# Two transform tables fetched by one transfer after the second attention pass

### Which function is being tuned?

```python
def _attn_ref(r, k, v, w, u):
    ...
    for t in range(S):
        kt, vt, rt, wt = (k[:, :, t], v[:, :, t], r[:, :, t], w[:, :, t])
        cur = np.einsum('bhd,bhe->bhde', u[None] * kt, vt)
        y[:, :, t] = np.einsum('bhd,bhde->bhe', rt, state + cur)
        state = wt[:, :, :, None] * state + np.einsum('bhd,bhe->bhde', kt, vt)
    return y.astype(np.float32)

def _moe_ref(x, w_ch1, w_ch2):
    X = np.fft.fft(x, axis=1)
    X = np.fft.fft(X, axis=2)
    mixed = np.real(X).astype(np.float32)
    u = x + mixed
    ...
    ch = np.maximum(un @ w_ch1, 0.0) @ w_ch2
    return (u + ch).astype(np.float32)
```

### What does the change do?

The two tables become one tile `TAB`, in the same place and of the same size, and `TABH` and `TABL` are views of it. The two transfers of the first pass go; one transfer of the same bytes is issued by GpSimd behind the last level of the second pass, ahead of its wait for the first output and its transfer of `W1H`. TensorE waits for one transfer in place of two.

```diff
-        TABH, TABL = sb("TABH", [P, TABLE], F32R), sb("TABL", [P, TABLE], F32R)
+        TAB = sb("TAB", [P, 2, TABLE], F32R)
+        TABH, TABL = TAB[:, 0, :], TAB[:, 1, :]
...
-                if lev == 1:
-                    for dst, src in ((TABH, dft[0]), (TABL, dft[1])):
-                        pool.dma_start(dst[:, :], src).then_inc(s_tab, 16)
 
             for lev in range(NLEV):
                 for q in range(2, 4):
                     level(q, lev)
 
+            pool.dma_start(TAB[:, :, :], dft.rearrange("x p n -> p x n")).then_inc(s_tab, 16)
             pool.wait_ge(s_y, 1)
             pool.dma_start(W1H[:, :], w1).then_inc(s_cast_w1, 16)
...
             def transform(b):
                 if b == 0:
-                    pe.wait_ge(s_tab, 2 * 16)
+                    pe.wait_ge(s_tab, 16)
                     pe.wait_ge(s_x, LANES)
```

### What does the profiler show before the change?

The page is one execution under the profiler, slowest core; times in us unless marked ns, Lnnn a source line. Parts: engine busy times, 40 slices in busy tenths (PEclk is TensorE's granted clock), DMA queues, the critical chain, the costliest instruction groups (busy, mean ns, idle before and its releaser), DMA issues.

```text
span 421.8 us, 10448 instructions
## 1 busy us (share of the span) xinstructions
PE 394.1 (93%) x4324; PEld 373.8 (89%) x4324; DVE 263.4 (62%) x523; ACT 169.8 (40%) x349; POOL 151.3 (36%) x165
## 2 busy tenths in 40 slices
PE   2666879999999999999999999999999999999997
PEld 1665778889899989999999999999899999899996
DVE  5987689999545674446553533215796862796762
ACT  4788455666141754113341121112663221564210
POOL 2999432989503561002000207771035010025000
PEclk9999999999999999999999999999999999999999
DMA  8990337564334000000042575530000002000002
GB/s 282 419 406 31 104 125 265 216 178 149 107 141 143 2 2 2 2 2 2 2 169 61 181 320 126 140 108 2 0 2 1 2 19 95 0 0 2 0 20 93
DMA packets 13080, 41.36 MB, mean 98 GB/s; under 512 B 1512, under 2 KB 5610, under 8 KB 12266
## 3 DMA queue, kind: packets, MB, share of 16 engines
q1 hardware_dynamic: 9648, 24.16, 17.3%
q0 software_dynamic: 1008, 13.01, 7.9%
q10 hardware_dynamic: 2378, 3.54, 2.4%
HBM read 37.16 MB, written 4.72 MB: 99 GB/s over the span
## 4 chain that ended last, share of the span: by engine, by line
PE 83%; POOL 5%; DVE 5%; issue 3%; ACT 2%; DMA 1%; SPq 0%; POOLq 0%; DVEq 0%; ACTq 0%
PE PS L1338 23%; PE PS L1340 22%; PE PS L1339 22%; PE PS L1366 4%; POOL R L508 3%; PE PS L1422 3%; DMA R<-r_dram 1%; POOL WP L493 1%; DVE TF L1017 1%; DVE ST L1008 1%; PE PS L1400 1%; PE PS L1433 1%; DVE AT L990 1%; PE PS L1545 1%; PE PS L1538 1%
## 5 line engine op out<-in xcount | busy, mean ns | idle before, releaser
L1160 DVE SCALAR_TENSOR_TENSOR HL<-PS,HH 128x384 fp32r<-128x384 f32 x48 | 26.8, 558 | 77.7 <-ACT HH L823 77.7
L823 ACT ACTIVATE HH<-PS 128x384 fp32r<-128x384 f32 x48 | 23.6, 492 | 90.7 <-PE PS L1340 90.7
L1338 PE MATMUL PS<-W2H,HH 128*128 128x384 f32 x144 | 49.7, 345 | 0.0
L1340 PE MATMUL PS<-W2H,HL 128*128 128x384 f32 x144 | 48.2, 335 | 0.0
L1339 PE MATMUL PS<-W2L,HH 128*128 128x384 f32 x144 | 48.2, 334 | 0.0
L1338 PE MATMUL PS<-UTH,W1H 128*128 128x384 f32 x138 | 47.7, 346 | 0.0
L1340 PE MATMUL PS<-UTH,W1L 128*128 128x384 f32 x138 | 46.2, 335 | 0.0
L1339 PE MATMUL PS<-UTL,W1H 128*128 128x384 f32 x138 | 46.1, 334 | 0.0
L508 POOL TENSOR_TENSOR R<-R,WP 128x384 f32<-128x384 f32 x40 | 40.2, 1007 | 9.5 <-ACT UK L685 5.0
L973 DVE TENSOR_TENSOR KW<-KW,WP 128x384 f32<-128x384 f32 x40 | 33.1, 828 | 8.9 <-PE PS L1366 8.4
L1340 PE MATMUL PS<-SGH,ZL 128*128 128x384 f32 x96 | 32.1, 334 | 0.0
(11 more groups left out here) (164 smaller groups left out, 982.3 us busy)
## 6 DMA issues: line engine op xcount, KB each, us to landing
KW<-kw_dram SPq DMA_DIRECT2D x6, 768.0 KB, 6.0
RAW<-w_dram SPq DMA_DIRECT2D x12, 384.0 KB, 4.5
R<-r_dram SPq DMA_DIRECT2D x8, 384.0 KB, 5.3
V<-v_dram SPq DMA_DIRECT2D x8, 288.0 KB, 6.5
W1H<-w_dram POOLq DMA_DIRECT2D x1, 2304.0 KB, 9.6
W2H<-w_dram POOLq DMA_DIRECT2D x1, 2304.0 KB, 9.3
SGH<-w_sgt_dram POOLq DMA_DIRECT2D x1, 2304.0 KB, 12.7
RAW<-w_sgt_dram SPq DMA_DIRECT2D x6, 384.0 KB, 3.3
```

What stands on the lines that cost most here:

```text
L823: act.activation(HH[:, f % HSLOT, :], hidden_bank(n, f), ACT.Relu).then_inc(s_hh, 1)
L1160: dve.scalar_tensor_tensor(HL[:, f % HSLOT, :], hidden_bank(n, f), 0.0, HH[:, f % HSLOT, :].bitcast(F32), ALU.max, ALU.subtract).then_inc( ...
L1338: pe.matmul(dst, lh, rh, start=start, stop=False)
L1340: return pe.matmul(dst, ll, rh, start=False, stop=stop)
```

### How fast was the old version?

| what | value |
|---|---|
| time, median of 3 runs | 428.63 us (425.17 to 428.72) |
| the profiled execution: its time | 423.83 us |
| the profiled execution: span of the instructions | 421.8 us |
| TensorE busy (matmul) | 394.1 us, 93% |
| VectorE busy | 263.4 us, 62% |
| ScalarE busy | 169.8 us, 40% |
| GpSimd busy | 151.3 us, 36% |
| moved by DMA | 41.36 MB, 98 GB/s on average |
| chain that ended last, by engine | PE 83%, POOL 5%, DVE 5%, issue 3%, ACT 2%, DMA 1% |

### What was predicted before the run?

No single engine bounds the first 65 us, a chain of waits through GpSimd, ScalarE, VectorE and TensorE; then nearly all TensorE. 428.6 - 0.7 (first pass), nothing added, gave 427.9 us, range 425.0 to 430.5.

### Did it help?

The kernel now needs 0.71% more time.

The changed kernel took 429.14 us in the median of 21 runs (428.55 to 431.27), the kernel before 427.13 us in 21 runs on the same chips (424.79 to 430.31). The ratio is 1.0071, with a 95% interval of 1.0052 to 1.0090: slower by 0.7%, which is small but clear. The profiled execution of the changed kernel took 428.99 us, with a span of 426.9 us and a mean granted clock of 0.988; that of before took 423.83 us, with a span of 421.8 us at 1.000, and is quicker than any of its 21 timed runs. A ratio leaves out the executions that were disturbed, over 1.5% above the fastest of their kernel; there were two, both with the tables issued in the first gap (the last experiment but one).

The account below looks back on a forecast made before the run.

Parts of the forecast that it names:

- Gain in the first pass: Two issues, 1.30 us, leave GpSimd's chain ahead of an R update; part becomes waiting, so 0.7 us is gained.
- The new issue: Behind GpSimd's second pass, ending at 46.0 us: free, since GpSimd then idles 2.20 us until W1H at 48.20.
- Landing: Tables and W1H, 5.93 MB at 365 GB/s, take 16.2 us; issued at about 45.5, both land by 65 us.
- So nothing is added: After the second pass, the moved transfer and later W1H add no time, leaving only the 0.7 us gain.
- The slower case: Both transfers at 240 KB per us: table near 70, TensorE stands 5 us, 433 us; slower by over 1%: 0.06.

Follow-up runs that it names:

- the last experiment but one: The one table transfer issued between GpSimd's first level of pair 0 and that of pair 1, against the kernel before: 430.79 us, ratio 1.0066.

### Why was the prediction wrong in its direction?

The forecast was 427.9 us, a gain of 0.7 us over 428.6; the measured time of 429.14 us lies in its range of 425.0 to 430.5 and within 1%, but the change made the kernel 0.71% slower, beyond the interval, where a small gain was forecast. That the number lay near is in part luck: it was counted from 428.6 us, the median of three runs, and 21 runs of the kernel before gave 427.13.

- **The main cause.** The new transfer shares the DMA engines with W1H, and TensorE's own instructions wait behind the two. TensorE stopped for 4.18 us at 58 us, in the middle of a group of matmuls with no wait in it, where the kernel before stops for 1.43 us. The packet with the instructions that it stood for began 4.95 us after TensorE had started on the block ahead of them, with some 440 GB/s of data under way; in the kernel before that time was 2.07 us. With only the traffic added and the first pass untouched, the stop was 3.91 us and the time 429.95 us (ratio 1.0078). With two transfers in place of one, at the new place, it was 4.18 us and 428.99 us. With one transfer in the old place it was 1.44 us and 426.45 us. With only one of the two tables moved, there were stops of 1.17 and 0.89 us, and 426.48 us. With the new traffic in place and W1H held back it fell to 1.17 us, and with neither of the two there it vanished.
- **That these are instructions** is shown by the shift, by the count and by the packets. 40 recorded matmuls put ahead moved the stop 39 matmuls up the program. The profile lists a queue of the kind "instruction" with 34 packets, 0.56 MB; TensorE executes 4324 matmuls and 4324 weight loads, 8648 / 34 = 254 instructions per packet, and two stops lay 126 matmuls, so 252 instructions, apart. In all thirteen traces these stops ended 1.2 to 1.5 us after the end of a packet of that queue. The Trainium skill (Runtime: NRT & Kernel Launch, Instruction fetch mechanics) says that engines refill their instruction memory in blocks of 16 KiB, 256 instructions; the trace agrees, each packet having 16,384 bytes. It also calls the cost of a block's border mostly hidden; here it was 4.18 us, and the measurement decides. That the queue named is TensorE's is not labelled in the profile: it is worked out from this count and these times.
- **Gain in the first pass: right.** The forecast took 1.30 us of issues off GpSimd's chain and counted 0.7 us. In the profiled executions GpSimd came to its last updates 0.97 us earlier (42.68 and 43.65). A VectorE update that began 2 us behind the old issues also lost its stretch (1.84 us at 18.55 before, 1.00 us after).
- **The new issue: right.** It was counted as free, and it lies in a gap in which GpSimd then still waits 2.82 us for the first output.
- **Landing: right.** The forecast had both transfers there by 65 us at 365 GB/s; at 440 GB/s the table landed near 57.7 and W1H near 63.2, and the first product with the table waited for ScalarE's `XH`.
- **"So nothing is added": the step that failed.** It checked only whether the bytes arrive in time for those who wait for them. It did not ask who else uses the DMA engines in the stretch, though the kernel before had the sign of it: a stop of 1.43 us put down to "issue" in mid-group, behind W1H's traffic alone. The term put at nothing measured 2.75 us of longer stop, and 1.27 us more behind it.
- **The slower case** was forecast as a table landing at 70 us and TensorE standing 5 us for it, giving 433 us. The stand came, 4 us long, but not for the table: a table issued earlier would not have cured it by itself (issued between the passes, ratio 1.0063, and in the first gap, 1.0066).

The 5.15 us by which the first product with the table is later (65.08 to 70.23) add up so, in the two profiled executions: -0.98 from the passes; +1.51 up to the first output, the clock being 0.50 from 43.6 to 47.0 us; +0.60 up to the stop, with 0.41 of it the small stop a block earlier; +2.75 from the stop; +1.27 behind it, where the clock is 0.50 until 67.5 us. The spans differ by the same 5.1 us, so nothing was given back later. The medians differ by only 2.0 us: the profiled execution of before was one at full clock, and most of its others were not. Of 35 runs of the kernel before, those with a mean clock of 1.000 mostly took 424.7 to 425.0 us and those at 0.984 some 429.2 us; the changed kernel was never above 0.992 and never under 428.55 us. A piece of half clock between 40 and 56 us stands in eight of the thirteen traces: in six of the seven with neither table issued at the old place, in two of the six with one or both there. So the moved issue may bring it, which no run tested; but it doesn't carry the loss. With the two early issues kept and the traffic added there was none of it in the trace, and the time was 429.95 us. And seven runs of the changed kernel had a mean clock of 0.992, which is about what the 6.8 us behind the stop take away by themselves (half of 6.8 in 427 us, an estimate); they took 428.55 to 429.22 us. The half clock behind the stop was there in all four traces with a stop of some 4 us; behind shorter stops it came in some (one of 1.44 us) and not in others (1.43 us in the kernel before).

What stays open: why the clock fell around 45 us in the profiled execution of the changed kernel, ahead of the new traffic; why the packet for a block comes so little ahead of its use; and the cause of a VectorE update that took 4.17 us in place of 0.55 when the tables were issued between the passes.

### What carries over to other kernels?

A transfer that is off every engine's path can still stop an engine, because a long unrolled program is itself read by DMA while it runs. Before moving a large transfer beside another, look for idle time marked "issue" in the middle of a group, and for the packets of the instruction queue around it: a late packet is the price already paid, and more traffic at that moment raises it. At the same place of the program the stop was nothing with no large transfer near, 1.43 us with 2.4 MB and 4.18 us with 5.9 MB; with 4.1 MB it was 0.89 us, but another 1.17 us had been paid a block earlier. "issue" alone is no proof: the longest such stop here, 5.39 us, was by all that surrounds it a wait for late inputs, and no instruction packet lay near it. A stop of 4 us on TensorE was paid a second time through the clock behind it. And holding the second transfer back by one output only handed the stop to the next block of the program.

### What did the runs show of the hardware?

- TensorE's program came in packets of 16,384 bytes, about 254 instructions by the count. TensorE went on 1.2 to 1.5 us after the end of the one that it had stood for.
- With no large transfer under way, or only the end of one, the next packet began 1.13 or 1.14 us after TensorE went on behind such a stop in nine of the thirteen traces (1.62 us in one), and a block of small matmuls at full clock still ended in a stop of 0.67 us (0.74 in the kernel before). With W1H or the tables moving it began 1.8 to 4.3 us after TensorE had started on the block, and with both moving, 5.9 MB at 440 GB/s, 4.95 us; the stop was then 4.18 us.
- In the changed kernel the granted clock fell to 0.50 (1.2 GHz) 2.7 us into the stop and stayed there for 6.8 us, and 47 matmuls of 64x48 took 2.69 us instead of 1.54. Behind stops of 0.89 and 1.17 us they took 1.54 us in three traces and 2.40 in a fourth, behind one of 1.44 us 2.55 us: below 4 us the clock fell in some traces and not in others.
- Two transfers issued by GpSimd 3.8 us apart shared the engines: W1H took 14.5 us to land beside the tables and 9.6 us without them.
